# Early identity products on TensorE, a split wait before the first scores, and a later load of the first values

**Trace summary.** The page is one execution under the profiler, slowest core; times in us unless marked ns, Lnnn a source line. Parts: engine busy times, 40 slices in busy tenths (PEclk is TensorE's granted clock), DMA queues, the critical chain, the costliest instruction groups (busy, mean ns, idle before and its releaser), DMA issues.

```text
span 788.5 us, 14905 instructions
## 1 busy us (share of the span) xinstructions
PE 772.7 (98%) x4600; PEld 605.7 (77%) x4601; DVE 500.2 (63%) x1238; ACT 296.3 (38%) x738; POOL 248.7 (32%) x305
## 2 busy tenths in 40 slices
PE   6999999999999999999999999999999999999996
PEld 3556555655888888888888888889998888888885
DVE  5788788876443367665676566754558465666653
ACT  4777676765110220113101221012227164554642
POOL 4766767676860000002000200002221323333333
PEclk9999999999999999999999999999999999999999
DMA  9253444421337410001000010000172476565563
GB/s 197 63 118 89 98 108 119 102 60 39 109 67 2 102 73 0 1 1 54 0 0 0 0 54 1 0 1 1 54 202 79 125 252 207 198 201 196 177 223 139
DMA packets 88154, 69.27 MB, mean 88 GB/s; under 512 B 66962, under 2 KB 66962, under 8 KB 88104
## 3 DMA queue, kind: packets, MB, share of 16 engines
q1 hardware_dynamic: 83192, 62.93, 30.0%
q0 software_dynamic: 3696, 5.38, 2.1%
q10 hardware_dynamic: 1216, 0.30, 0.2%
HBM read 62.97 MB, written 8.84 MB: 91 GB/s over the span
## 4 chain that ended last, share of the span: by engine, by line
PE 73%; DMA 14%; issue 5%; DVE 3%; POOL 2%; POOLq 1%; ACT 0%; SPq 0%; DVEq 0%
PE psum L1382 49%; DMA xg<-out_dram,rec_next 7%; PE psum L1330 7%; PE psum L1352 6%; PE psum L1301 6%; DMA out_dram<-y_rows,rec_now 4%; PE psum L1283 2%; DMA out_dram<-y_rows,rec_early 2%; PE psum L1429 1%; DVE neg_max L914 1%; POOL rec_next L641 1%; PE psum L1490 1%; DVE we L1227 1%; PE psum L1433 1%; POOLq L395 0%
## 5 line engine op out<-in xcount | busy, mean ns | idle before, releaser
L812 ACT ACTIVATE g<-psum 128x512 f32<-128x512 f32 (+1 forms) x80 | 44.5, 556 | 306.8 <-PE psum L1382 306.8
L1114 DVE TENSOR_TENSOR g<-psum,g 128x512 f32<-128x512 f32 (+1 forms) x80 | 51.1, 638 | 157.5 <-ACT g L812 157.3
L596 POOL DMA_INDIRECT lists<-rec,slot_i x18 | 19.2, 1069 | 331.0 <-DVE slot_i L1052 327.1
L571 POOL TENSOR_SCALAR probs<-probs,row_inv 128x384 f32<-128x384 f32 (+2 forms) x96 | 99.0, 1042 | 54.9 <-DVE row_inv L921 54.9
L1382 PE MATMUL psum<-x_hi,wi_hi 128*128 128x512 f32 x256 | 100.1, 391 | 0.0
L1382 PE MATMUL psum<-x_hi,wi_lo 128*128 128x512 f32 x256 | 99.7, 389 | 0.0
L1382 PE MATMUL psum<-x_lo,wi_hi 128*128 128x512 f32 (+1 forms) x256 | 99.6, 389 | 0.0
L714 ACT ACTIVATE probs<-psum,neg_max 128x576 f32<-128x576 f32 (+2 forms) x144 | 74.6, 527 | 33.8 <-DVE neg_max L914 32.4
L1144 DVE TENSOR_TENSOR we<-w_half,we x96 | 59.0, 685 | 33.5 <-ACT we L696 33.5
L696 ACT ACTIVATE we<-w_half (+1 forms) x112 | 60.1, 620 | 31.1 <-PE psum L1581 27.8
L914 DVE TENSOR_REDUCE neg_max<-psum 128x1 f32<-128x576 f32 (+2 forms) x144 | 63.0, 484 | 13.6 <-PE psum L1330 13.6
(11 more groups left out here) (237 smaller groups left out, 1491.7 us busy)
## 6 DMA issues: line engine op xcount, KB each, us to landing
w_half<-in_moe_w_dram SPq DMA_DIRECT2D x64, 512.0 KB, 4.2
out_dram<-x_rows SPq DMA_DIRECT2D x18, 256.0 KB, 2.1
q_rows<-in_q_dram SPq DMA_DIRECT2D x30, 144.0 KB, 3.0
k_rows<-in_k_dram SPq DMA_DIRECT2D x30, 144.0 KB, 3.2
v_rows<-in_v_dram SPq DMA_DIRECT2D x32, 128.0 KB, 2.3
w_raw<-in_moe_w_in_dram SPq DMA_DIRECT2D x16, 256.0 KB, 3.6
w_raw<-in_moe_w_out_dram SPq DMA_DIRECT2D x16, 256.0 KB, 2.5
wide_x<-w_rows SPq DMA_DIRECT2D x4, 256.0 KB, 5.4
```

The costliest lines, as they stand in the source:

```text
L571: pool.tensor_scalar(p, p, row_inv[:, j, m:m + 1], None, ALU.mult).then_inc(short_normed, 1)
L1114: dve.tensor_tensor(g_f, h_at(f, first, last), g_f, ALU.subtract).then_inc(g_done, 1)
```

**Timings so far.**

- time, median of 3 runs: 791.15 us (790.19 to 792.12)
- the profiled execution: 790.21 us, span 788.5 us
- TensorE busy: 772.7 us (98%)
- VectorE busy: 500.2 us (63%)
- ScalarE busy: 296.3 us (38%)
- GpSimd busy: 248.7 us (32%)
- chain that ended last, TensorE's share: 73%

**Task.**

```python
def _attn_ref(q, k, v):            # 4 batches, 8 heads, 576 rows, 64 wide, float32
    scores = scale * np.matmul(q, k.transpose(0, 1, 3, 2))
    mask = block_i >= block_j      # blocks of 64 rows
    scores = np.where(mask, scores, -1000000000.0)
    scores = scores - np.max(scores, axis=-1, keepdims=True)
    attn = np.exp(scores)
    attn = attn / (np.sum(attn, axis=-1, keepdims=True) + 1e-09)
    return np.matmul(attn, v).astype(np.float32)

# then, on x of 2304 tokens, 512 wide
h = x @ w_in;  x = (h - np.tanh(h)) @ w_out
# then each token with x @ w_skip > 0 goes through one of 8 experts:
# y = gate * (maximum(x @ w1[e], 0) @ w2[e]);  out = x + y
```

**Patch.** TensorE multiplies the identity with itself eight times, in 128 x 128 float32, as soon as the identity is there; the product goes to PSUM where block 8's scores are written later, and nothing reads it. The wait for both turns ahead of a pair's first scores becomes a wait for the first turn ahead of block 5, and one for the second turn between block 5 and block 8. The rows of pair 1 are loaded before the values of pair 0.

```diff
@@ SyncE
             for n in range(2):
                 for h in range(2):
                     load_first(sp, q, q_rows, n, h)
+            load_pair(1)
             load_values(sp, 0)
-            load_pair(1)
             load_raw(0)
             load_raw(1)
@@ TensorE
             pe.wait_ge(ident_ready, 1)
+            for n in range(8):
+                pe.matmul(scores(8)[:, 0:P], ident[:], ident[:], start=True, stop=True, skip_group_check=True)
             pe.wait_ge(bank_zero, 5)
             pe.wait_ge(swap_ready, 2)
@@ score(u, j)
                 if j == 0:
-                    pe.wait_ge(act_free, A_TURN["k", u, 1])
-                    pe.wait_ge(dve_free, D_TURN["q", u, 1])
+                    pe.wait_ge(act_free, A_TURN["k", u, 0])
+                    pe.wait_ge(dve_free, D_TURN["q", u, 0])
...
                     product(1, 5, 0, BLK * 6).then_inc(five_scored, 1)
+                    pe.wait_ge(act_free, A_TURN["k", u, 1])
+                    pe.wait_ge(dve_free, D_TURN["q", u, 1])
                     product(0, 8, 0, 512)
                     pe.wait_ge(five_scored, u + 1)
                     mm = product(0, 8, 512, SEQ)
```

**Forecast.** The prediction took the first 12 us's chain (rows, turns, copies, scores, maxima) as the bound, then saturated TensorE. Scores 0.96, turns 0.3 less 0.3, block 5 0.5 us: about 1.5, 1.4 after later losses; 789.7 us, between 788.2 and 791.3.

**Outcome.** The kernel needs nearly the same time, 0.28% less.

| | before | after |
|---|---|---|
| time, median | 791.25 us (9 runs, 790.19 to 792.12) | 789.02 us (9 runs, 788.58 to 790.11) |
| the profiled execution | 790.21 us, span 788.5 us | 790.11 us, span 788.5 us |
| TensorE busy | 772.7 us | 774.9 us |

The ratio is 0.9972, with a 95% interval of 0.9963 to 0.9981, so the kernel became faster by 1.5 to 2.9 us. The profiled execution of the changed kernel (790.11 us) is the longest of its nine, and that of the kernel before (790.21 us) lies beside the lowest of its nine (790.19 us). So the two spans are equal although the medians differ. The traces must therefore be compared stage by stage.

The account below looks back on a forecast made before the run.

Parts of the forecast that it names:

- The clock: Before the first scores: TensorE, idle till 4.92 us, runs at a lower clock; identity products should bring it up before the scores.
- The first scores, 0.96 us: First twelve score instructions: at the raised clock they take 1.26 us instead of 2.22, saving 0.96 us.
- The turns, 0.3 us gained and 0.3 us lost: First turns, 2.17 us with copies: clock rising midway saves about 0.3 us; products running past the rows' landing cost about 0.3.
- Block 5's early start, 0.5 us: First scores: block 5, released by the first turn, begins in TensorE's 0.54 us idle for queries and hides about 0.5 us.
- The load order: Pair 1's rows, awaited until 11.25 us, are issued some 2 us earlier, which keeps them from taking the gain back.
- Through to the end: After the start: TensorE is busy 70.00 of 70.00 us from 30 to 100 us, so the shift should reach the end.
- 0.1 us per pair for the added waits: Slower case: two further waits cost about 0.1 us in each of 16 pairs; about 792.0 us, chance of slower 0.08.
- the 1.5 us of the sum: Start of the kernel: the predicted savings on scores, turns and block 5, less the products' delay, together about 1.5 us.
- the forecast of 1.4 us: Whole kernel: gain left of about 1.5 us after some loss in later stages, giving 789.7 us.

**Why the prediction was right, and where its sum was off.**

The main cause that the traces show for the faster kernel is that the first pair's turns and scores ran at TensorE's fast pace instead of its slow one, while the rows of the second pair had already arrived when they were wanted. The first score instructions of the program (twenty of them) took 2.00 us instead of 3.27, the second pair's first scores began at 16.89 us instead of 18.03, and this 1.14 us was still there as 1.12 us at 593 us, where the experts begin. It is about half of the measured 2.2 us; the other half stays open. Two parts take part in it, the identity products and the new load order, as starts in single traces show:

- Without the identity products, but with the rest of the change, TensorE's clock rose at 9.07 us instead of 6.15, the second pair's first scores began at 17.65 us, and the time was 790.80 us beside 791.25 before (ratio 0.9984, interval 0.9961 to 1.0006). The time alone does not show that the products are needed.
- Without the new load order, but with the rest, TensorE waited 2.25 us for the second pair's rows and the second pair's first scores began at 18.75 us. The time was 790.82 us beside 790.68 (ratio 1.0004, interval 0.9983 to 1.0026).
- Without the split wait (block 5, the first row block that is scored, waits again for all turns), but with both others, they began at 16.62 us, and the time was 789.49 us beside 791.25 (ratio 0.9975, interval 0.9950 to 0.9999). So the split wait is not needed.

Point by point:

**The clock.** The prediction read the slow start as TensorE's lower clock after idleness and expected the identity products to end it before the scores. That held in the changed kernel: a turn of 96 columns took 0.368 us at the start of the kernel before and 0.246 us at the end of the turns of the changed one. The traces' record of the clock agrees: it begins with the full clock at 6.15 us in the changed kernel (5.77 us in a second trace of it) and at 11.10 us in the kernel before, where the first score instructions had all been slow. By the Trainium skill, "TensorE: Matmul & The Clock Gate", Part 1, an engine that has been idle runs at half its 2.4 GHz and is released by sustained activity, and the moment varies from run to run by about half a microsecond either way. The traces agree with the half (turns begin 160 ns apart before the rise and 82 ns apart after it) and with the release, but the moment varied by far more. In the five traces of kernels with the products, which start at 1.74 us, it was 5.07, 5.77, 6.15, 7.72 and 11.33 us; in the four without them, where TensorE starts at 4.8 to 4.9 us, it was 9.07 to 11.10 us. The 11.33 us is the kernel with the products alone, whose twenty score instructions took 3.26 us. That case was not foreseen. The products make an early rise possible, not certain, and that it came early in the traced execution of the changed kernel is in part luck.

**The first scores, 0.96 us.** The prediction took this from the length of the same instructions at the fast pace. With products and load order but no split wait VectorE's first maxima began 1.30 us after the first score, and in the kernel before 9.86 - 7.61 = 2.25 us after it. The difference is 0.95 us, so the term was right.

**The turns, 0.3 us gained and 0.3 us lost.** The prediction let the faster turns of rows and their later start cancel. The turns began 0.39 us later behind the last product (5.31 instead of 4.92 us) and in the changed kernel still ended 0.2 us earlier (6.88 instead of 7.07 us), so they gained 0.6 us. Both terms were too small, and their sum, 0.2 us instead of nothing, was off by little. Only 0.06 us of it got through: VectorE's copies of the turned queries, one behind the other, ended at 7.41 us instead of 7.47.

**Block 5's early start, 0.5 us.** This is the term that was off in size. The prediction took the whole 0.54 us in which TensorE was idle for the queries. But block 8, the other block of the first scores, still waits for the copy of the second turn, and at the fast pace that copy ended only about 0.25 us after the first one (both together 0.82 us, the first 0.57). From the first score to the maxima it took 1.49 us with the split wait and 1.30 without, so of the 0.25 us in which block 5 starts early an estimate from these rows leaves 0.25 - (1.49 - 1.30) = 0.06 us. Alone, at the slow pace, the split wait moved the maxima from 9.86 to 9.68 us, 0.18 us. With these sizes the terms come to 0.95 + 0.06 + 0.06 = 1.07 us, and the maxima of the changed kernel began 1.08 us earlier.

**The load order.** That it keeps the rows of the second pair from taking the gain back was right, and it was more than a safeguard. In the kernel before, the third scores waited for two things: the turns of rows that were there at 11.25 us, ending at about 12.1, and exponentials at 12.57 us. Earlier rows alone cannot help, as they are not the last of the two: with the load order alone the kernel took 790.32 us beside 790.68. Earlier exponentials alone can gain at most the 0.47 us between the two, and less when the rows come late: with products and split wait but the old order they came at 11.97 us, the third scores began at 12.75 us, and the kernel took 790.82 us beside 790.68.

**Through to the end.** The prediction let the shift pass through a saturated TensorE, and feared 0.1 us per pair for the added waits. TensorE is busy 70.00 of 70.00 us from 30 to 100 us in the changed kernel too, and from pair to pair it takes 50.84 - 39.68 = 11.16 us, as before. The added waits cost nothing there. The shift at the start, 1.14 us, is less than the 1.5 us of the sum and less than the measured 2.2 us, so that the forecast of 1.4 us came within 0.8 us of the measured gain is partly luck. What the rest of the measured gain is stays open, and no trace shows a gain beyond the start. Part of it can be scatter: in another timing the kernel before had a median of 790.68 us over 35 runs, where it is 791.25 us here. The last stage, a chain of gathering and storing rows by DMA, shifts single executions by about as much: in the traced run of the changed kernel a row store and a gathering took 4.82 and 5.17 us where the same took 3.08 and 2.77 before and the whole 1.1 us was lost, and with products and load order alone a late gathering of 5.63 instead of 4.38 us took back 1.25 of 1.41 us. A second timing of the changed kernel did not repeat the gain: its median was 791.70 us beside 791.25, a ratio of 1.0015 with an interval of 0.9977 to 1.0053, wide enough for the shift at the start and for none. In its traced execution, of 799.65 us, TensorE stood still for 8.3 us from 282.8 us on, which hides the start.

**What to carry to other kernels.**

Where two waits that end close together stand ahead of an instruction (here 0.47 us apart), test a faster path for both together: the earlier loads alone gave no gain in time, nor did a faster start with the old loads, and the two together shortened the kernel. Work that only keeps TensorE active can pay where the engine would be idle anyway. Its last product should end before the data land: here it delayed the turns by 0.4 us, and where the clock then rose late the maxima came 0.37 us later. Whether fewer products would do was not tried. A shift of about a microsecond is read with more certainty at marks in the trace (the same instruction of a later stage in both kernels) than from medians that a last stage bound by DMA scatters by as much.

**What the runs showed of the hardware that was not expected.**

The moment at which TensorE's clock rises differs between executions that do the same until then. Two executions of the changed kernel rose at 6.15 and 5.77 us. The kernel with the products alone and the one with products and split wait issued the same instructions up to 7.4 us, all slow, and rose at 11.33 and 7.72 us. Three views of instructions by line show it in the lengths, each from about 5.6 to 7.2 us (duration in ns, min/median/max, then first and last start). The kernel with the products alone:

```profile
L1285 PE MATMUL psum<-ident,q_rows x6: 367/368/368, 6.0 to 7.1; 96*128 96x96 f32 x6
```

the changed kernel:

```profile
L1286 PE MATMUL psum<-ident,q_rows x6: 246/246/351, 6.0 to 6.6; 96*128 96x96 f32 x6
```

and the kernel with products and load order:

```profile
L1285 PE MATMUL psum<-ident,q_rows x6: 246/246/246, 5.5 to 6.4; 96*128 96x96 f32 x6
```

All three began the products at about 1.75 us, and the same turns took 368 ns in one and 246 ns in the others. The clock column of the profile does not show the slow start. These are busy times by window (us, busy and count by engine, granted clock, DMA share, GB/s) of the kernel with the products alone, which worked at the slow pace throughout this stretch:

```profile
5.00:10.00 5.00, 4.46 (x31) 2.90 (x34) 0.92 (x2) 0.82 (x2) 0.08 (x1) 1.00 0.97 219
```

The trace's record of the clock begins only with the first rise, here at 11.33 us, and the column reads 1.00 where there is no record. A later fall is recorded: in the execution in which TensorE stood still from 282.8 to 291.1 us the column reads 0.50 from 286 to 295 us. In a start of a few microseconds the lengths of like instructions are the better clock.
